# Expert stage: transposes on VectorE and through DRAM instead of on TensorE, and the up product two tiles ahead of the down product

## The diff under test

The transposes of tiles 0 to 2 (h) and 0 to 4 (x) stay on TensorE. For the others VectorE turns h straight from PSUM, and x from the gathered rows, in blocks of 32x32 into `turned`; one DMA writes the three parts (h in two halves, x) to a scratch tensor in DRAM, and four DMAs read them back with the blocks exchanged into `swapped`. The order within a partition puts the four values of one token beside each other, so TensorE's stationary operand is now read with a stride of four elements. Relu is applied where the high and the low part are made from `swapped`. x of tile i+2 travels together with h of tile i. TensorE's order becomes up of tile i+2, down of tile i, up of tile i+3, down of tile i+1. Rows are gathered four tiles ahead in place of two. The table of tiles has two more columns.

```diff
...
-COLS = SLOT_TILES + 1
+COLS = SLOT_TILES + 3
+Q = 4
+QP = P // Q
+MOVED = 3
...
+    blocks = [nc.dram_tensor(f"blocks{s}", (MOVED * Q, QP, DM), F32, kind="Internal").ap() for s in range(2)]
...
+    h_sb = place("h_sb", (P, FE), where=at[0])
+    turned = place("turned", (P, MOVED, DM))
-    h_sb = place("h_sb", (P, FE))
-    hT_hi = place("hT_hi", (P, KE, P), F32R)
+    xg1 = place("xg1", (P, ROW))
+    hT_hi = place("hT_hi", (P, 2, P, Q), F32R)
-    hT_lo = place("hT_lo", (P, KE, P), F32R)
-    ye = place("ye", (P, 2, DM))
-    xg1 = place("xg1", (P, ROW))
-
+    hT_lo = place("hT_lo", (P, 2, P, Q), F32R)
+    swapped = place("swapped", (P, MOVED, P, Q))
+    ye = place("ye", (P, 2, DM))
-    xe = place("xe", (P, 2, 2, KD, P), F32R)
+    xe = place("xe", (P, 2, 2, P, Q), F32R)
...
+    def split_xe_moved(dve, i, s):
+        dve.wait_ge(swapped_in, (i - 4) * Q * 16)
+        moved, hi, lo = swapped[:, 2], xe_hi[:, s], xe_lo[:, s]
+        nc.vector.tensor_copy(hi, moved).then_inc(xe_done, 1)
+        dve.wait_ge(xe_done, 2 * i + 1)
+        nc.vector.tensor_tensor(lo, moved, hi.bitcast(F32), ALU.subtract).then_inc(xe_done, 1)
 
...
                 act.wait_ge(hT_done, 2 * i + o + 1)
                 if free[o]:
                     act.wait_ge(ye_done, free[o])
-                nc.scalar.copy(high[:, 4 * o:4 * o + 4].rearrange("p k t -> p (k t)"), bank[2 + o]).then_inc(hT_hi_done, 1)
-        def tile(i):
+                nc.scalar.copy(by_block(high[:, o]), bank[2 + o].rearrange("p (k t) -> p k t", k=Q)).then_inc(hT_hi_done, 1)
+        def high_moved(i, high=hT_hi):
+            act.wait_ge(swapped_in, (i - 2) * Q * 16)
+            for o in range(2):
+                if high is hT_hi:
+                    act.wait_ge(ye_done, i)
+                nc.scalar.activation(high[:, o], swapped[:, o], ACT.Relu).then_inc(hT_hi_done, 1)
+        def move_out(i, s):
+            act.wait_ge(h_turned, 2 * (i - 2))
+            act.wait_ge(x_turned, i - 2)
+            act.dma_start(blocks[s].rearrange("(o t) j c -> (t j) o c", o=MOVED), turned).then_inc(turned_out, 16)
+        def move_in(i, s):
+            act.wait_ge(turned_out, (i - 2) * 16)
+            act.wait_ge(hT_lo_done, 2 * i)
+            act.wait_ge(xe_done, 2 * i + 4)
+            for q in range(Q):
+                act.dma_start(swapped[q * QP:(q + 1) * QP].rearrange("p o (t i) k -> p (o t) (i k)", i=QP),
+                              blocks[s].rearrange("a j (q c) -> q j a c", q=Q)[q]).then_inc(swapped_in, 16)
+        def next_w1(i):
             with act.If(entry(act, i, NEW_NEXT) == 1):
                 act.wait_ge(h_done, 2 * i)
                 split_w1(act, True, entry(act, i, RUN) + 1)
-            relu(i, False)
+        def new_w2(i):
             with act.If(entry(act, i, NEW_HERE) == 1):
                 split_w2(act, True, entry(act, i, RUN))
-        def pair(m):
-            hT_part(2 * m)
-            tile(2 * m + 1)
-            hT_part(2 * m + 1)
-            tile(2 * m + 2)
+        def tile(i, s):
+            high_moved(i)
+            move_in(i + 1, 1 - s)
+            next_w1(i + 2)
+            new_w2(i + 1)
+            move_out(i + 2, s)
+        def pair(n):
+            tile(2 * n + 3, 1)
+            tile(2 * n + 4, 0)
         split_w2(act, True, 0, (3,))
         relu(0, True)
...
         pairs = pairs_of(act)
         with act.If(entry(act, 1, NEW_NEXT) == 1):
             split_w1(act, True, 1)
-        tile(2)
-        in_pairs(act, pairs, pair)
-        hT_part(pairs * 2, hT_last[0])
+        next_w1(2)
+        relu(2, False)
+        new_w2(2)
+        hT_part(2)
+        next_w1(3)
+        move_out(3, 1)
+        next_w1(4)
+        move_in(3, 1)
+        new_w2(3)
+        move_out(4, 0)
+        in_later_pairs(act, pairs, pair)
+        later = later_of(act)
+        high_moved(later * 2 + 3)
+        move_in(later * 2 + 4, 0)
+        high_moved(later * 2 + 4, hT_last[0])
     def dve_experts(dve):
         def scale_y(i, s):
...
             dve.wait_ge(ye_free, i - 1 + 2)
             return nc.vector.tensor_scalar(ye[:, s], bank[5 + s], slot_scale[:, bass.ds(i, 1)], None, ALU.mult)
-        def tile(i, s):
+        def low_moved(i, hT=(hT_hi, hT_lo)):
+            high, low = hT
+            for o in range(2):
+                dve.wait_ge(hT_hi_done, 2 * i + o + 1)
+                nc.vector.scalar_tensor_tensor(low[:, o], swapped[:, o], 0.0, high[:, o].bitcast(F32),
+                                               ALU.max, ALU.subtract).then_inc(hT_lo_done, 1)
+        def in_blocks(a):
+            return a.rearrange("p (k q j) -> p q k j", q=Q, j=QP)
+        def out_blocks(a):
+            return a.rearrange("p (q i k) -> p q k i", q=Q, i=QP)
+        def turn_h(i, o):
+            dve.wait_ge(h_done, 2 * i + o + 1)
+            nc.vector.transpose(out_blocks(turned[:, o]), in_blocks(bank[o])).then_inc(h_turned, 1)
+        def turn_x(i, s, uses):
+            dve.wait_ge(gathered[s], 16 * (uses + 1))
+            nc.vector.transpose(out_blocks(turned[:, 2]), in_blocks(xg[s][:, 0:DM])).then_inc(x_turned, 1)
+            keep_scale(i, xg[s])
+        def next_w1(i):
             with dve.If(entry(dve, i, NEW_NEXT) == 1):
                 split_w1(dve, False, entry(dve, i, RUN) + 1)
-            if not isinstance(i, int):
-                split_xe(dve, i + 1, 1 - s)
+        def new_w2(i):
             with dve.If(entry(dve, i, NEW_HERE) == 1):
                 split_w2(dve, False, entry(dve, i, RUN))
-        def pair(m):
-            hT_rest(dve, 2 * m)
-            scale_y(2 * m - 1, 1).then_inc(ye_read, 1)
-            tile(2 * m + 1, 1)
-            hT_rest(dve, 2 * m + 1)
-            scale_y(2 * m, 0).then_inc(ye_read, 1)
-            tile(2 * m + 2, 0)
+        def turn(i, s, half):
+            if not isinstance(i, int) or i > 3:
+                dve.wait_ge(turned_out, (i - 3) * 16)
+            turn_h(i, 0)
+            next_w1(i)
+            turn_h(i, 1)
+            turn_x(i + 2, s, half + 1)
+        def tile(i, s, half):
+            scale_y(i - 1, 1 - s).then_inc(ye_read, 1)
+            low_moved(i)
+            turn(i + 2, s, half + 1)
+            split_xe_moved(dve, i + 3, 1 - s)
+            new_w2(i + 1)
+        def pair(n):
+            tile(2 * n + 3, 1, n + 1)
+            tile(2 * n + 4, 0, n + 2)
         split_xe_early(dve, 2, 0)
         split_xe(dve, 3, 1)
         with dve.If(entry(dve, 1, NEW_NEXT) == 1):
             split_w1(dve, False, 1)
         scale_y(0, 0).then_inc(ye_read, 1)
-        tile(2, 0)
+        next_w1(2)
+        new_w2(2)
+        hT_rest(dve, 2)
+        scale_y(1, 1).then_inc(ye_read, 1)
+        split_xe(dve, 4, 0)
+        turn(3, 1, 1)
+        turn(4, 0, 2)
+        split_xe_moved(dve, 5, 1)
+        new_w2(3)
         pairs = dve.value_load(n_pairs[0:1, 0:1], min_val=PAIRS_MIN, max_val=PAIRS_MAX)
-        in_pairs(dve, pairs, pair)
-        hT_rest(dve, pairs * 2, hT_last)
-        scale_y(pairs * 2 - 1, 1).then_inc(ye_read, 1)
-        scale_y(pairs * 2, 0).then_inc(last_ye, 1)
+        in_later_pairs(dve, pairs, pair)
+        later = later_of(dve)
+        scale_y(later * 2 + 2, 0).then_inc(ye_read, 1)
+        low_moved(later * 2 + 3)
+        scale_y(later * 2 + 3, 1).then_inc(ye_read, 1)
+        low_moved(later * 2 + 4, hT_last)
+        scale_y(later * 2 + 4, 0).then_inc(last_ye, 1)
     def pool_experts(pool):
...
                                          bounds_check=NT - 1, oob_is_err=False).then_inc(stored[s], 16)
         def tile(i):
-            if 2 < i < COLS - 2:
-                gather(i + 2)
+            if i < COLS - 4:
+                gather(i + 4)
             if i > 1:
                 pool.wait_ge(stored[i % 2], 16 * (i // 2))
                 pool.sem_inc(ye_free, 1)
...
                 pe.wait_ge(early, 2)
             pe.wait_ge(w1_lo_done, run * PARTS + PARTS)
             for o in range(2):
+                if not isinstance(i, int) or i > 3:
+                    pe.wait_ge(h_turned, 2 * (i - 4) + o + 1)
                 for k in range(KD):
                     if between is not None and (o, k) in between:
                         between[o, k]()
                     for m, (x, w) in enumerate(((xe_hi, w1_hi), (xe_hi, w1_lo), (xe_lo, w1_hi))):
-                        ins = nc.tensor.matmul(bank[o], x[:, s, k, :], w[:, bass.ds(half + (k * FE + o * 512), 512)],
+                        ins = nc.tensor.matmul(bank[o], x[:, s, :, k], w[:, bass.ds(half + (k * FE + o * 512), 512)],
                                                start=(k == 0 and m == 0), stop=(k == KD - 1 and m == 2))
                 ins.then_inc(h_done, 1)
...
                 if k == KE // 2:
                     pe.wait_ge(hT_lo_done, 2 * i + 2)
                 for m, (h, w) in enumerate(((high, w2_hi), (high, w2_lo), (low, w2_hi))):
-                    ins = nc.tensor.matmul(bank[5 + s], h[:, k, :], w[:, bass.ds(half + k * DM, DM)],
```

(109 more changed lines are left out.)

## The program it belongs to

```python
# retention over q, k, v (B=4, H=8, S=768, D=64), its output as x (3072, 512); a gated feed-forward; then:
logits = x @ w_gate                       # 8 experts, top 1
e_idx = np.argmax(logits, axis=1)
gate_w = softmax(logits)[np.arange(N), e_idx]
eom = 1.0 / (1.0 + np.exp(-(x @ w_output_gate)))
for e in range(8):
    mask = e_idx == e
    h = np.maximum(x[mask] @ w1[e], 0.0)  # 512 -> 1024
    ye = h @ w2[e]                        # 1024 -> 512
    out[mask] = gate_w[mask, None] * eom[mask, e, None] * ye
```

## Where the time went without the edit

| what | value |
|---|---|
| time, median of 3 runs | 1022.56 us (1021.37 to 1022.87) |
| span of the profiled execution | 1019.2 us |
| TensorE busy | 1009.2 us (99%) |
| VectorE busy | 596.2 us (58%) |
| ScalarE busy | 283.9 us (28%) |
| chain of waits, TensorE's share | 96% |
| of it: feed-forward products (lines 1074, 1102) | 38%, 19% |
| of it: up and down product of the experts (1440, 1464) | 15%, 15% |
| of it: turns of h and of x (1448, 673) | 2%, 1% |

### Profiler output for the unedited kernel

How to read it: one execution, slowest core, us unless ns; L and a number is a source line. 1 busy time by engine, 2 the same in 40 slices (tenths; PEclk the granted TensorE clock), 3 DMA queues, 4 the chain that set the end, 5 groups by cost and what they waited for, 6 DMA issues and landing times.

```text
span 1019.2 us, 17541 instructions
## 1 busy us (share of the span) xinstructions
PE 1009.2 (99%) x5742; PEld 835.5 (82%) x5743; DVE 596.2 (58%) x1339; ACT 283.9 (28%) x491; POOL 119.5 (12%) x108
## 2 busy tenths in 40 slices
PE   8999999999999999999999999999999999999998
PEld 6898888888888888888888888887888888888886
DVE  4455432667577747774777688676644535454642
ACT  3544332221221122112211212132434333333431
POOL 5781000000000000000000000001211221111211
PEclk9999999999999999999999999999999999999999
DMA  9999600511151133104210433012753425254311
GB/s 361 377 328 327 162 1 0 119 48 42 59 107 42 42 79 88 52 32 110 66 52 22 119 130 124 22 42 73 269 192 122 163 92 170 76 186 146 120 36 38
DMA packets 56042, 118.13 MB, mean 116 GB/s; under 512 B 8997, under 2 KB 23781, under 8 KB 55472
## 3 DMA queue, kind: packets, MB, share of 16 engines
q1 hardware_dynamic: 51200, 103.40, 32.3%
q0 software_dynamic: 4480, 13.91, 4.1%
q10 hardware_dynamic: 304, 0.09, 0.0%
HBM read 100.57 MB, written 17.61 MB: 116 GB/s over the span
## 4 chain that ended last, share of the span: by engine, by line
PE 96%; DMA 2%; DVE 1%; POOL 0%; SPq 0%; issue 0%; ACT 0%; DVEq 0%; POOLq 0%
PE bank L1074 38%; PE bank L1102 19%; PE bank L1440 15%; PE bank L1464 15%; PE bank L1448 2%; DMA rows<-in_steps 2%; PE bank L594 1%; PE bank L564 1%; PE bank L673 1%; PE bank L608 1%; DVE probs L522 1%; PE bank L576 1%; POOL q_dec L460 0%; SPq L384 0%; PE bank L1139 0%
## 5 line engine op out<-in xcount | busy, mean ns | idle before, releaser
L1006 DVE SCALAR_TENSOR_TENSOR products<-y_sb,gate_row 128x512 f32<-128x512 f32 x320 | 221.0, 691 | 13.0 <-ACT y_sb L824 2.9
L1074 PE MATMUL bank<-x_hi,wab_hi 128*128 128x512 f32 x576 | 224.2, 389 | 0.2 <-issue 0.2
L1074 PE MATMUL bank<-x_hi,wab_lo 128*128 128x512 f32 x576 | 224.1, 389 | 0.0
L1074 PE MATMUL bank<-x_lo,wab_hi 128*128 128x512 f32 x576 | 224.1, 389 | 0.0
L1440 PE MATMUL bank<-w,xe 128*128 (+1 forms) x648 | 158.9, 399 | 0.2 <-issue 0.2
L1440 PEld LDWEIGHTS bank<-w,xe 128*128 128x128 f32 x648 | 119.3, 188 | 27.9 <-issue 1.5
L1020 DVE TENSOR_TENSOR g_sb<-bank,b_sb 128x512 f32<-128x512 f32 x72 | 49.7, 691 | 139.0 <-PE bank L1074 139.0
L1074 PEld LDWEIGHTS bank<-x_hi,wab_hi 128*128 128x128 f32 x576 | 108.1, 188 | 22.8 <-issue 0.4
L1074 PEld LDWEIGHTS bank<-x_hi,wab_lo 128*128 128x128 f32 x576 | 108.1, 188 | 22.5
L1074 PEld LDWEIGHTS bank<-x_lo,wab_hi 128*128 128x128 f32 x576 | 108.1, 188 | 22.4
L1102 PE MATMUL bank<-wo_hi,g_hi 128*128 128x512 f32 x288 | 112.9, 392 | 0.0
(11 more groups left out here) (179 smaller groups left out, 1063.5 us busy)
## 6 DMA issues: line engine op xcount, KB each, us to landing
raw<-in_w SPq DMA_DIRECT2D x64, 512.0 KB, 5.9
gate_row<-xT_dram SPq DMA_DIRECT2D x80, 256.0 KB, 3.2
rows<-in_steps SPq DMA_DIRECT2D x20, 768.0 KB, 7.6
rows<-in_steps SPq DMA_DIRECT2D x24, 256.0 KB, 8.4
wab_raw<-in_weights SPq DMA_DIRECT2D x24, 256.0 KB, 9.4
x_rows<-y_sb SPq DMA_DIRECT2D x6, 1024.0 KB, 8.6
xT_dram<-x_all SPq DMA_DIRECT2D x4, 1024.0 KB, 14.1
x_raw<-xT_dram SPq DMA_DIRECT2D x16, 256.0 KB, 8.2
```

The lines of the kernel that those rows point to most:

```text
L1006: nc.vector.scalar_tensor_tensor(products, y_sb[:, t], 1.0, gate_row[e % GATE_SLOTS], ALU.mult, ALU.mult, accum_out=L3[:, t, e:e + 1]).the ...
L1074: ins = nc.tensor.matmul(to, wab(w, f, j), x[s][:, k, :], start=(k == 0 and m == 0), stop=(k == KD - 1 and m == 2))
```

## Timing with the edit

The edit cost 10.7% of the run time.

The changed kernel takes 1131.57 us (median of 4 runs, 1129.49 to 1133.24) against 1022.68 us for the kernel before in the same runs. The ratio is 1.1067, with a 95% interval of 1.105 to 1.1085. It is 109 us slower.

A forecast was written before the change was run, and what follows sets the result against it. TensorE was taken to bound the expert stage. Changes of expert 28 us, start and end 6, some 20 tiles -2 gave +32, less about 15 for overlap: about +17, so 1040 us, 998 to 1080 in 8 of 10 cases.

The forecast's parts named there:

- TensorE is the bound, and 31 us of transposes go: Expert stage: TensorE bounds without a gap; 0.87 us off 24 tiles and 0.44 us off 22, about 31 us.
- The round trip eats the gain in every tile: Loop from down of i-1 to up of i+3: 13.5 us against 11.1 covered, so tiles stay at 12.3 us.
- the reads (10 us): Four reads filling `swapped`: 10 us with their issue, taken from x_raw loads of 7.8 to 9.3 us.
- 4 us for each of seven changes of expert: VectorE's weight splits delay moves by 3 to 5 us and weight loads share queues: 4 us per change, 28 us.
- 15 us taken off for overlap with slack: Whole sum: about 15 us off +32 for waits that overlap with slack, leaving about +17 us.
- Start and end at 3 us each: Up 5 right behind up 4, and last copies without an up product to cover them: 3 us each.

## Afterwards

### Why the direction was right and the size wrong

The forecast was 1040 us, 998 to 1080; measured were 1131.6 us. The kernel before took 1022.7 us beside it.

**The main cause.** The change puts a round trip through DRAM into a loop with one `turned`, one `swapped` and one `hT_hi` buffer, and at each change of expert this loop meets the weights twice (w1 and w2): their loads share the DMA engines with it, and their splits stand ahead of its steps on VectorE and ScalarE. With the loads cut to an eighth the kernel took 1093.0 us, with the splits cut to an eighth 1089.2 us, with both 1050.5 us, against 1131.6 us as it was and 1022.7 us before. So 39 and 42 of the 109 us lost go to these two, and they add to 81. The runs with cuts were made once each, and they left the first change of expert at full size. The other 28 us were not cut apart further. They hold a saving of 31 us of transposes against 31.6 us of waits that were left with both cuts made (13.3 us around the first change, 8.7 us at the end, 8.7 us at the next five changes, where an eighth of each split still stood in the way, and 0.8 us elsewhere), products run at a lower clock behind the waits, and slower weight loads.

**TensorE is the bound, and 31 us of transposes go.** Right: before, it had no gap in the expert stage, where the eight transposes of h took 0.87 us and the four of x 0.44 us in each tile.

**The round trip eats the gain in every tile.** The path was right, its length wrong. The forecast had each tile stay at the old 12.3 us, because the copies of h (2 us), the reads (10 us) and the copies of x (1.4 us) would take 13.5 us, more than two products. It named the stretch that decides, from the end of a down product to the x of the up product after next, and TensorE waited 84.8 us for x there and 9.8 us for h. But in a tile without a split, with loads and splits cut, 2.4 us went by from the end of the down product to the first read, 6.0 to 7.4 us with the reads (some 2 us of issue and at least 4 us for the last) and 1.15 us with the copies of x. That is 0.4 to 2 us less than two products of 5.68 us, and such a tile had no wait. The 10 us came from loads that came four at a time, 7.8 to 9.3 us each. So the ordinary tile was forecast too slow and the change of expert much too fast; that the first error made up for part of the second is luck.

**4 us for each of seven changes of expert.** This is the step that failed. The forecast put 28 us on all seven changes. Cutting loads and splits from the third expert on, at six changes, gave back 81 us, 13.5 us for each, and not all that they cost, since an eighth of each was left. The forecast had the splits in the way (3 to 5 us) and named the shared queues, but not that the two come together by the program's own order: the end of a split frees the raw weights and so starts the next loads, and the same end lets VectorE go on to the step that the move waits for. Behind one split of w2 the loads began at 866.32 us, the reads at 868.14 us, and the read that landed last took 11.57 us where one alone takes about 4. The split of w1 for the next expert, some 30 us later, does the same to the move out: 10.05 us where 3.6 is usual. TensorE stood 9.0 us at the first and 2.3 and 4.2 us behind the second. The Trainium skill says, on its page "DMA: Bandwidth & Descriptors", section "Issuing engines are not separate DMA queues", that DMAs started by different engines run on the same 16 DMA engines and interleave; the trace agrees, with 11.57 against about 4 us for a read issued by ScalarE while SyncE's loads were under way. Nor did the forecast have what happens where an expert has only three tiles and the two splits follow each other after about one tile. There the copies of x stand behind both splits in VectorE's order, and TensorE waited 7.6 or 7.7 us at each such change even with the loads cut to an eighth (8.5 to 9.5 us in the changed kernel).

**15 us taken off for overlap with slack.** No run shows such a gain. The loop has at most 2 us to spare in an ordinary tile, too little for delays that made TensorE wait 8 to 11 us, and the two cuts, which give 38.6 and 42.4 us alone and 81.0 together, show no part that one would hide from the other.

**Start and end at 3 us each.** Too small. The first waits in the loop were 2.2 and 11.4 us (the second holds the first move out, 9.94 us beside loads), and at the end 7.8 and 1.9 us. With no up product left between the last down products, the down product ahead of the last waits for the whole read, issued only behind the low part of the tile before it.

**The clock was not in the sum.** In the windows below (changed kernel; from and to in us, length, busy time of TensorE's products, its weight loads, VectorE, ScalarE and GpSimd, granted clock, DMA share, GB/s) TensorE idles 8 us, and the granted clock is 0.50, the 1.2 GHz level, when it starts again; some 5 us later it is 1.00, or 2.4 GHz.

```profile
939.30:947.30 8.00, 0.00 (x1) 0.00 (x0) 1.12 (x2) 1.15 (x2) 0.00 (x0) 0.66 0.96 259
947.40:950.00 2.60, 2.60 (x6) 2.15 (x7) 1.95 (x3) 0.00 (x0) 0.46 (x1) 0.50 0.00 0
950.00:952.50 2.50, 2.50 (x8) 2.00 (x8) 0.00 (x0) 0.00 (x0) 1.82 (x2) 0.59 0.63 183
952.50:955.40 2.90, 2.90 (x14) 2.90 (x13) 1.23 (x2) 1.50 (x2) 0.00 (x0) 1.00 1.12 248
```

Three up products behind waits of 2.2 to 2.4 us took 6.10 us, at a granted clock of 1.00; twelve behind waits of 2.2 to 11.4 us took 7.35 to 8.15 us, together 20 us more. The last two down products took 7.7 and 7.6 us, where one behind a wait of 0.5 to 1.0 us took 6.05 us: together 3 us more. So a wait of TensorE costs its own length and up to 2 us behind it; of four waits of 2.2 to 2.4 us one had this cost and three had not. The Trainium skill's page "TensorE: Matmul & The Clock Gate", section "HAM oscillation — how this bites in real kernels", describes this for waits on DMA: TensorE falls to the slow level in the wait and begins the next tile slow. The rows above agree, with 0.50 behind 8 us of idle time, and the three products of 6.10 us show that not each wait has it.

**The strided operand was left out.** A weight load took 311 to 315 ns where it had taken 188. Most of it hides behind the products: a product without a wait took 5.68 us against 5.57 us with neighbouring operands, and with these the kernel was 5.6 us faster.

**VectorE's turns had no term.** The sum has no time for them in VectorE's order. One of 128x512 took 1.12 us for h from PSUM and 1.10 for x from SBUF, some 3.3 us in each tile for the three of them. What they cost TensorE was not tested alone.

The account for TensorE: idle +100.2 us; transposes -31; products +42, of which 23 by the clock and about 6 by the stride. A product that starts behind a wait shows some 0.4 us of filling, by which about 8 us more can be estimated for 20 such products; the rest, about 5 us, was not separated further. That is +111 us, the difference of the spans (1130.5 less 1019.2).

What stays open: larger or doubled buffers, and another order of splits and moves, were not tried, so how much of the 81 us a better order would give back with the weights whole isn't known. Nor was the kernel timed with the first change of expert cut as well. Letting TensorE turn x again, with h still moved, gave only 29.8 us (1101.7 us): the waits for x stayed, once for each change, because the split of x stands behind VectorE's split of w1, which stands behind ScalarE's reads.

### What to carry to other kernels

Before work moves from the bounding engine to a round trip through memory, follow the whole loop that the single buffers close, find the latest start and the time by which it must be back, and hold it against the worst transfer, not the median: here about 4 us from issue to landing were the rule, and the 10 to 12 us beside the weights' loads set part of the time. Then put into the same loop all that stands between its steps in each engine's order, and count it where two such pieces fall into one tile. Look for what the same event releases: a split that frees a load buffer and also unblocks a move starts both transfers together. In an in-order engine a late transfer delays also the work behind it that needs none of it, and most of TensorE's waits (here 12 of 15 ahead of an up product) cost extra time at the lower clock.

### What the hardware showed that was not expected

A transpose of 128x512 f32 in blocks of 32x32 took VectorE 1.12 us, 1.6 times as long as a plain pass of that size (0.69 us). Writing the interleaved layout from PSUM (stride of four elements in the output) took 1.10 us in VectorE and 1.11 us in ScalarE, against 0.69 and 0.59 us. From SBUF with contiguous output VectorE's copy took 0.43 us. Reading the stationary operand with a stride of four f32 values raised its load from 188 to 311 ns, and yet the whole product became only 2% longer (5.68 against 5.57 us). Issuing four DMAs from ScalarE took about 2 us, and up to 4.3 us while weights were loading.
